# Moving the subtraction for the low half of x from VectorE to GpSimd, in two pieces

### What does this kernel compute?

```python
q_bits = (np.einsum('bhsd,dk->bhsk', q, proj) > 0)     # k_bits the same; 6 bits make a bucket
mask = q_bucket[:, :, :, None] == k_bucket[:, :, None, :]
scores = np.where(mask, scale * np.matmul(q, k.transpose(0, 1, 3, 2)), -1e9)
attn = np.exp(scores - np.max(scores, axis=-1, keepdims=True))
attn = attn / (np.sum(attn, axis=-1, keepdims=True) + 1e-09)
x = np.matmul(attn, v)              # to (1536, 512)
h = np.maximum(np.maximum(x @ w1, x @ w2), x @ w3)     # 512 -> 768
x = h @ w_out                                          # 768 -> 512
h = x @ w_in                                           # 512 -> 2048
g = np.where(h >= 1, h, np.where(h <= -1, 0.0, (h + 1) ** 2 / 4))
out = g @ w_out2                                       # 2048 -> 512
```

### Which lines change?

`x_sum` gets a column of its own for every pair and lies in the same memory as `x_low`; evictions go there. The rounding reads from there, and the subtraction writes over what it reads. For pairs 0 to 5 GpSimd subtracts, half of the columns at a time: the first half in slot 6 of the pair two later, the second in slot 0 of the pair three later, each behind the remainder of queries. The second half of pair 5 comes behind the last normalisation. VectorE keeps the subtractions of pairs 6 and 7. The evictions' wait for the subtraction is gone, and a third pair is unrolled ahead of GpSimd's loop.

```diff
     x_high = sb("x_high", [P, PAIRS, S], F32R)
+    sums = nc.sbuf_tensor("x_sum", [P, PAIRS, S], F32)
+    x_sum = sums.__enter__()
+    sums.__exit__(None, None, None)
     x_low = sb("x_low", [P, PAIRS, S], F32R)
...
-        ("x_sum", [P, S], F32),
...
-                    sp.wait_ge(x_low_ready, PAIRS + 2)
+                    sp.wait_ge(x_low_ready, 2 * PAIRS)
...
+        def cut_sums(at, j, done):
+
+            if done is not None:
+                pool.wait_ge(x_high_ready, done)
+            at_x = (slice(None), bass.ds(at, 1), slice(j * HALF, (j + 1) * HALF))
+            nc.gpsimd.tensor_tensor(x_low[at_x].rearrange("p a q -> p (a q)"),
+                                    x_sum[at_x].rearrange("p a q -> p (a q)"), x_high[at_x].rearrange("p a q -> p (a q)").bitcast(F32),
+                                    ALU.subtract).then_inc(x_low_ready, 1)
...
                 if i == 0 and more:
                     cut_queries(h + 1, 1 - n)
+                if begun >= 2 and s == TILES:
+                    cut_sums(pair - 2, 0, pair - 1)
+                if begun >= 3 and s == 0:
+                    cut_sums(pair - 3, 1, None)
                 if i == GROUP and more:
...
-        with pool.Fori(2, PAIRS - 1) as pair:
-            slots(pair, 2, False)
-        slots(PAIRS - 1, 2, True)
+        slots(2, 2, False)
+        with pool.Fori(3, PAIRS - 1) as pair:
+            slots(pair, 3, False)
+        slots(PAIRS - 1, 3, True)
         for s in range(LAG_NORM):
             normalise(PAIRS, s, False)
+        cut_sums(PAIRS - 3, 1, None)
...
-        def evict(pair, s, j, begun):
+        def evict(pair, s, j):
...
                 dve.wait_ge(attended, 2 * pair + (head + 1))
-                if begun >= 2 or head + 2 * begun >= 2:
-                    dve.wait_ge(x_low_ready, pair + (1 if head % 2 == 0 else 0))
-            nc.vector.tensor_copy(x_sum[own, j * HALF:(j + 1) * HALF],
+            at_x = (own, bass.ds(pair + head // 2, 1), slice(j * HALF, (j + 1) * HALF))
+            nc.vector.tensor_copy(x_sum[at_x].rearrange("p a q -> p (a q)"),
                                   bank[held_in, 6 + head % 2, 0:HALF]).then_inc(evicted, 1)
-
-        def split_low(pair):
-
-            at_x = (slice(None), bass.ds(pair - 2, 1), slice(None))
-            dve.wait_ge(x_high_ready, pair - 1)
-            nc.vector.tensor_tensor(x_low[at_x].rearrange("p a q -> p (a q)"), x_sum[:, :],
-                                    x_high[at_x].rearrange("p a q -> p (a q)").bitcast(F32),
-                                    ALU.subtract).then_inc(x_low_ready, 1)
...
-                if begun >= 2 and s == TILES - 1:
-                    split_low(pair)
```

More of the change, by code:

```diff
@@ L160, in program @@
     k_main, k_mask = ([a[f"{n}{i}"] for i in two] for n in ("k_main", "k_mask"))
-    x_sum = a["x_sum"]
     q_raw, k_raw, v_raw, both_raw = ([a[f"{n}{i}"] for i in two] for n in ("q_raw", "k_raw", "v_raw", "both_raw"))
@@ L508, in evict @@
                 act.wait_ge(attended, 2 * pair + (head + 1))
-                if begun >= 2 or head + 2 * begun >= 2:
-                    act.wait_ge(x_low_ready, pair + (1 if head % 2 == 0 else 0))
-            nc.scalar.activation(x_sum[own, j * HALF:(j + 1) * HALF], bank[held_in, 6 + head % 2, 0:HALF],
-                                 ACT.Copy).then_inc(evicted, 1)
+            nc.scalar.activation(x_sum[own, pair + head // 2, j * HALF:(j + 1) * HALF],
+                                 bank[held_in, 6 + head % 2, 0:HALF], ACT.Copy).then_inc(evicted, 1)
         def round_x(pair):
             act.wait_ge(evicted, 4 * pair - 4)
-            high_of(x_high[:, bass.ds(pair - 2, 1), :].rearrange("p a q -> p (a q)"),
-                    x_sum[:, :]).then_inc(x_high_ready, 1)
+            at_x = (slice(None), bass.ds(pair - 2, 1), slice(None))
+            high_of(x_high[at_x].rearrange("p a q -> p (a q)"),
+                    x_sum[at_x].rearrange("p a q -> p (a q)")).then_inc(x_high_ready, 1)
         def slots(pair, begun, last):
@@ L552, in round_out @@
             act.wait_ge(evicted, 4 * pair + 4)
-            high_of(x_high[:, pair, :], x_sum[:, :]).then_inc(x_high_ready, 1)
+            high_of(x_high[:, pair, :], x_sum[:, pair, :]).then_inc(x_high_ready, 1)
         for s in range(LAG_T):
@@ L557, in _ @@
             if s < 2:
-                evict(PAIRS, 0, s, 2)
+                evict(PAIRS, 0, s)
         round_out(PAIRS - 2)
@@ L561, in _ @@
             for j in two:
-                evict(PAIRS, head * TILES, j, 2)
+                evict(PAIRS, head * TILES, j)
         round_out(PAIRS - 1)
@@ L630, in _ @@
         nc.vector.memset(credit[:, 9:10], 0.0).then_inc(y_low_ready, 4)
-        nc.vector.memset(credit[:, 8:9], 0.0).then_inc(x_low_ready, 2)
         nc.vector.memset(credit[:, 5:6], 0.0).then_inc(dve_zeros, 1)
@@ L716, in slots @@
                     for j in two:
-                        evict(pair, s, j, begun)
+                        evict(pair, s, j)
                 if s % GROUP == 1 and (begun or s > 1):
@@ L749, in _ @@
             dve.wait_ge(sums_free[j], 1)
[L750 to L753, removed]
+        dve.wait_ge(x_high_ready, PAIRS - 1)
+        nc.vector.tensor_tensor(x_low[:, PAIRS - 2, :], x_sum[:, PAIRS - 2, :],
+                                x_high[:, PAIRS - 2, :].bitcast(F32), ALU.subtract).then_inc(x_low_ready, 2)
+        dve.wait_ge(x_high_ready, PAIRS)
+        nc.vector.tensor_tensor(x_low[:, PAIRS - 1, :], x_sum[:, PAIRS - 1, :],
+                                x_high[:, PAIRS - 1, :].bitcast(F32), ALU.subtract).then_inc(x_low_ready, 2)
         for j in two:
```

### Where does the old version spend its time?

The page is one execution under the profiler, slowest core; times in us unless marked ns, Lnnn a source line. Parts: engine busy times, 40 slices in busy tenths (PEclk is TensorE's granted clock), DMA queues, the critical chain, the costliest instruction groups (busy, mean ns, idle before and its releaser), DMA issues.

```text
span 713.9 us, 12506 instructions
## 1 busy us (share of the span) xinstructions
PE 697.2 (98%) x3988; PEld 602.4 (84%) x3988; DVE 406.0 (57%) x734; ACT 315.8 (44%) x614; POOL 393.8 (55%) x451
## 2 busy tenths in 40 slices
PE   7799999999999999999999999999999999999997
PEld 5576666666666699999999999989999999999996
DVE  4878998989988544522444444424452244444443
ACT  4777787887786411111333334321111133333432
POOL 3776877777675824424755455362442475554541
PEclk8999999999999999999999999999999999999999
DMA  7335334433512221102121222333110212112202
GB/s 232 88 95 152 100 93 129 139 93 100 144 49 102 63 83 44 44 22 82 62 72 59 60 82 63 104 95 125 44 44 22 81 53 79 59 59 73 74 15 88
DMA packets 25115, 58.30 MB, mean 82 GB/s; under 512 B 3476, under 2 KB 5524, under 8 KB 25096
## 3 DMA queue, kind: packets, MB, share of 16 engines
q1 hardware_dynamic: 23368, 54.92, 25.3%
q10 hardware_dynamic: 1728, 3.15, 1.2%
HBM read 51.40 MB, written 3.15 MB: 76 GB/s over the span
## 4 chain that ended last, share of the span: by engine, by line
PE 87%; DVE 7%; issue 3%; DMA 1%; SPq 0%; DVEq 0%; POOL 0%; ACT 0%
PE bank L933 22%; PE bank L935 22%; PE bank L934 22%; PE bank L872 7%; PE bank L842 5%; PE bank L889 4%; PE bank L892 3%; DVE pt L662 2%; DVE k_mask L652 2%; DVE minus_max L704 2%; PE bank L829 1%; DVE x_low L697 1%; DMA q_mask<-k_mask 1%; PE bank L858 1%; DMA both_raw<-k_t 0%
## 5 line engine op out<-in xcount | busy, mean ns | idle before, releaser
L355 POOL TENSOR_TENSOR gate_cell<-identity 1x1 f32<-1x1 f32 x145 | 29.7, 205 | 291.1 <-PE bank L935 233.2
L430 POOL TENSOR_TENSOR ring_low<-ring_raw,ring_high 128x512 fp32r<-128x512 f32 (+2 forms) x52 | 106.0, 2038 | 4.3
L498 ACT ACTIVATE weights<-bank,minus_max 128x768 f32<-128x768 f32 x96 | 86.6, 902 | 41.0 <-DVE minus_max L704 36.1
L704 DVE TENSOR_REDUCE minus_max<-bank 128x1 f32<-128x768 f32 x96 | 91.6, 954 | 20.0 <-PE bank L892 19.1
L395 POOL TENSOR_SCALAR weights<-weights,row_inv,row_uniform 128x768 f32<-128x768 f32 x96 | 97.2, 1019 | 0.0
L933 PE MATMUL bank<-x_high,ring_high 128*128 x288 | 96.4, 335 | 0.0
L935 PE MATMUL bank<-x_high,ring_low 128*128 x288 | 96.4, 335 | 0.0
L934 PE MATMUL bank<-x_low,ring_high 128*128 x288 | 96.3, 335 | 0.0
L935 PE MATMUL bank<-y_high,ring_low 128*128 128x384 f32 x256 | 86.2, 337 | 0.0
L933 PE MATMUL bank<-y_high,ring_high 128*128 128x384 f32 x256 | 86.2, 337 | 0.0
L934 PE MATMUL bank<-y_low,ring_high 128*128 128x384 f32 x256 | 86.0, 336 | 0.0
(11 more groups left out here) (96 smaller groups left out, 1340.1 us busy)
## 6 DMA issues: line engine op xcount, KB each, us to landing
ring_raw<-w_up SPq DMA_DIRECT2D x12, 768.0 KB, 4.5
ring_raw<-w_in SPq DMA_DIRECT2D x32, 256.0 KB, 2.7
out_raw<-w_out SPq DMA_DIRECT2D x32, 256.0 KB, 2.7
q_raw<-q_t SPq DMA_DIRECT2D x16, 384.0 KB, 4.6
k_raw<-k_t SPq DMA_DIRECT2D x16, 384.0 KB, 5.5
both_raw<-q_t SPq DMA_DIRECT2D x16, 192.0 KB, 3.2
both_raw<-k_t SPq DMA_DIRECT2D x16, 192.0 KB, 3.4
v_raw<-v_r SPq DMA_DIRECT2D x16, 192.0 KB, 2.4
```

The source lines that it names most:

```text
L430: nc.gpsimd.tensor_tensor(ring_low[n][:, 0:cols], ring_raw[n][:, 0:cols], ring_high[n][:, 0:cols].bitcast(F32), ALU.subtract).then_inc(rin ...
L498: nc.scalar.activation(weights[:, i, :].rearrange("p (j k) -> p j k", j=2), bank[:, 2 * (i % 2):2 * (i % 2) + 2, 0:HALF], ACT.Exp, bias=mi ...
L704: nc.vector.tensor_reduce(minus_max[:, s:s + 1], bank[:, 2 * (i % 2):2 * (i % 2) + 2, 0:HALF], AX.XY, ALU.max, negate=True).then_inc(max_r ...
```

### What were the times without the change?

| | us |
|---|---|
| time, median of 3 | 715.86 |
| the profiled execution's own time | 715.69 |
| its span in the profile | 713.9 |
| PE busy (share of the span) | 697.2 (98%) |
| DVE busy | 406.0 (57%) |
| ACT busy | 315.8 (44%) |
| POOL busy | 393.8 (55%) |

### Did it help?

The kernel needs nearly the same time, 0.42% less.

The changed kernel takes 712.67 us (median of 8 runs, 711.74 to 713.9) against 715.85 us for the one before (median of 8, 714.89 to 717.09): 3.2 us less. The ratio is 0.9958, 95% interval 0.9948 to 0.9968, so 2.3 to 3.7 us.

A forecast was written before the change was run, and what follows sets the result against it. TensorE, nearly always busy, was taken to set attention's time, held up once in each pair of heads. Removing 6 x 0.61 = 3.7 us, with GpSimd's added pieces fitting its idle time, gave 715.86 - 3.7 = 712.2 us, range 711.2 to 714.2.

The forecast's parts named there:

- The cost of the subtraction, read from TensorE's rhythm: Attention, two TensorE slots mid-pair: 5.02 us with VectorE's subtraction against 4.41 us without, so 0.6 us in each pair.
- How many pairs: Attention, pairs 2 to 7: six pairs hold the subtraction, so 6 x 0.61 = 3.7 us leave the path.
- The reason that was not asked for: VectorE's subtraction in attention: said to cost 0.6 us in each pair although it lasts longer on VectorE.
- What was added: GpSimd in attention: twelve 128x384 pieces of about 0.9 us, fitting idle times of 1.92 and 2.15 us.
- The last piece, ahead of the first chunk of the second stage: GpSimd at the end of attention: the last piece precedes the first ring chunk, which was expected ready in time.
- The way to the other side: GpSimd pieces take 2.5 us, delaying normalisation 0.6 us at twelve places: 719.4 us; slower by over 0.3% had chance 0.05.

### Why was the prediction right, and where its sum was off?

The forecast was 712.2 us, 3.7 us less; measured were 712.67 us, 3.2 us less (2.3 to 3.7 by the interval, so the forecast gain lies at its edge). The kernel works eight pairs of heads, numbered 0 to 7, each in slots 0 to 11; pairs 2 to 6 run in a loop, and pair 7 is written out behind it. A burst is the group of products with the values that TensorE starts in every other slot.

- **The main cause, shown.** In the five pairs of the loop VectorE's subtraction for the low half of x, in slot 5, came some 0.05 us after GpSimd had begun a normalisation of the attention weights. It stood until that one ended, and lasted 1.75 us instead of 0.95. VectorE has only 0.97 us free there before the next scores, so its next copy of turned weights came late, TensorE waited for it, and TensorE's bursts of slots 5 and 7 lay 5.02 us apart instead of 4.41. Taking the instruction out of VectorE's order gave back 0.6 us in each of five pairs, 3.0 us in the traces. With the subtraction put back whole on VectorE in the changed kernel (all else kept) the time was that of the kernel before: 715.7 us, against 716.29 us for that kernel in the same runs. In the kernel before, with the subtraction left on VectorE and one wait that keeps GpSimd's normalisation behind it, the time was 713.08 us, the subtraction took 0.95 us, and the bursts lay 4.44 us apart.
- **The cost of the subtraction, read from TensorE's rhythm: right.** The forecast compared two slots with the subtraction (5.02 us) with two that have the same evictions and none (4.41 us). After the change both are 4.41 us. The instruction's own 1.75 us, or the 1.03 us that the chain of waits gives it, would have been the wrong price.
- **How many pairs: the term that was mis-sized.** The forecast multiplied by six, 6 x 0.61 = 3.7 us; 3.0 us were measured between the same two bursts of both traces. The sixth is the last pair, and it gained nothing: its bursts of slots 5 and 9 lay 9.08 us apart before and 9.07 us after. There the subtraction and the normalisation began within some 0.01 us of each other, and the subtraction took 0.96 us, which fit in VectorE's idle time; GpSimd's normalisation was stretched to 1.75 us in its stead. The row of the instruction (0.96 us in the last pair, 1.75 us in the others) was there to be read. 5 x 0.6 = 3.0 us would have given 712.8 us.
- **The reason that was not asked for.** The forecast noted that the subtraction lasted longer on VectorE than its cost and left it there. That length was nearly all of the cost: without the hold, 0.03 to 0.05 us of the 0.61 us were left in each pair of the loop. That six pairs instead of five still fell in the forecast range is owed to the small size of the term, 0.6 us, and not to a reading of the last pair.
- **What was added: right.** GpSimd got twelve pieces of the subtraction, half of the columns each. A piece of 128x384 was put at 0.9 us from GpSimd's subtraction for the queries, 64x768 in 1.81 us; it takes 0.98 to 1.00 us. Both pieces of a pair fit in GpSimd's idle time, with 1.05 and 1.19 us left. The changed kernel without the twelve pieces took 712.44 us, the same within its interval. The forecast didn't ask whether the pieces would themselves be held. None was: in all twelve places VectorE runs only maxima, copies and evictions beside them, which read PSUM, and these keep their lengths (0.96 and 0.55 us).
- **The last piece, ahead of the first chunk of the second stage: right.** GpSimd runs it before it splits the first chunk of the second stage's weights into a high and a low half. It runs from 232.95 to 233.93 us, the chunk's low half is ready at 239.07 us, and TensorE's first product begins at 240.68 us.
- **The way to the other side** (a piece of 2.5 us that delays the next normalisation) did not come about: no piece took more than 1.003 us. Its price of 0.6 us at each of twelve places was too high as well: where GpSimd idles 2.15 us, a piece of 2.5 us is 0.35 us too long.
- **The new place of the sums, and the evictions' wait for the subtraction that is gone,** bring nothing by themselves: kept, with the subtraction back on VectorE, they gave a ratio of 1.0 (0.9991 to 1.0009).

The Trainium skill, page SBUF — State Buffer, section Who interferes with whom, says that a VectorE instruction with two inputs in SBUF contends with a GpSimd instruction that reads SBUF. Its section Summary: rules for kernel authors says that the second one to issue fully blocks until the first finishes. The traces agree that one stands for the whole of the other: the subtraction took 1.75 us behind a normalisation and 0.95 us with GpSimd idle. By the Trainium skill, same page, section Who interferes with whom, "Issue order, not op shape, decides who blocks". Here the same pair of instructions came out the one way five times and the other way once. In that one case no run shows the order of issue: the recorded starts lie 0.01 us apart, GpSimd's the earlier.

### What carries over to other kernels?

When one instruction has two durations in the same kernel, look at what the neighbour engine runs at its start: here VectorE's subtraction, with two SBUF inputs, and GpSimd's normalisation stood behind each other, and the record of the one that stood holds the wait (1.75 us instead of 0.95). Take the price of such an instruction from the bounding engine's rhythm, place by place (the loop and the pairs written out apart), not from its duration. Before moving the work, see whether an order between the two engines is enough: a wait on the engine with slack gave here what moving the work gave (ratios 0.9953 and 0.9958 to the kernel before).

### What did the runs show that I had not expected?

- **A tiny instruction can stand too.** VectorE's timeline in the kernel before, statistics of three columns, at a place where GpSimd runs three normalisations in a row (their ends lie at 231.64, 232.61 and 233.57 us):

```profile
231.64 0.18 DVE L671 TENSOR_SCALAR row_alone<-minus_max 128x3 f32<-128x3 f32 x1
231.74 0.91 DVE L673 TENSOR_SCALAR row_uniform<-minus_max 128x3 f32<-128x3 f32 x1
232.74 0.84 DVE L677 SCALAR_TENSOR_TENSOR row_sum_eps<-row_sum,row_alone 128x3 f32<-128x3 f32 x1
233.62 0.18 DVE L680 RECIPROCAL row_inv<-row_sum_eps 128x3 f32<-128x3 f32 x1
```

  L673 and L677 take 0.16 to 0.17 us where GpSimd is idle, and here 0.91 and 0.84 us; they end at 232.65 and 233.58 us, each just behind the end of a normalisation. L673 has a single tensor as its input, L677 has two. No run here isolated this place, so that GpSimd holds them is read from their ends and not shown by a run.
- **The same hold, longer, off the path.** VectorE's two last subtractions took 3.45 and 3.06 us in the changed kernel against 2.52 and 2.17 us before, beside GpSimd's subtractions for the low halves of two weight chunks (3.46 and 3.51 us), which now had more left to run when they began: the first began at 236.43 us, GpSimd's ended at 239.07 us, and VectorE's at 239.88 us, 0.81 us later. TensorE did not need them yet.
